# A sweep in float32 pieces over attention and two expert layers: filler matmuls left out, last tiles done by halves, a new order of work

## The edit

The filler matmuls, both those ahead of the list and the `x` words in it, are gone. The tile that ends the first layer of each block (tile 5) and the very last tile of the kernel are computed in two halves of 256 columns, in two PSUM banks: the first half is added by VectorE, and transposed or stored, while the second is computed. For tile 5 the down before it, whose sum it continues, is split in the same way. So such a tile takes twelve matmuls of 256 columns in place of six of 512. The list `FIRST` keeps its entries up to `a17` in their order (without the `x` words), is newly ordered from up 4 on, and now reaches to up 13, which a general step laid out before. `SECOND` is newly ordered, covers one up more, and holds the first transpose addition (`tT1*`) of the next block.

```diff
         FIRST = """
-            lq0 lk0 lk1 x5 s0 lq1 e0 lk2 load1.0 x2 s1 n0 e1 lk3 lq2 n1 lq3 lq4 x11 s2 t0 w1a.0 lv0 x2 t1 lk4 lq5 v0 e2 lg0 hA0 s3
...
-            load2.5 lo3.22 d2.1 lo3.21 a16 w1s.4 v17 d2.2 g17 a17 m4.1 gmax0 d3.3 m4.5 d3.4 gmax1 w1a.5 w1s.5 m4.2 m4.6 d3.5 m4.3
-            c4.11 c4.12 d3.0 m4.7 w2.4 lo4.11 gmax2 c4.22 lo4.12 d3.1 m4.4 c4.21 gmax3 lo4.22 lo4.21 load1.7 load2.6 gmax4 d3.2
...
+            a17 w2.4 w1a.5 m4.1 d3.3 gmax0 m4.5 d3.4 m4.2 d3.5 w1s.5 c4.11 m4.6 d3.0 lo4.11 load1.7 m4.3 c4.12 gmax1 gmax2 m4.7
+            c4.22 lo4.12 d3.1 m4.4 lo4.22 c4.21 lo4.21 d3.2 gmax3 rows0 gmax4 m5.1 m5.5 m5.2 c5.11 m5.6 load2.6 w1a.6 m5.3 c5.12
...
         SECOND = """
...
-            tT20 d0.2 lA0 hA1 tT40 hT0 lA1 turn.1 tT11 d1.2 d0.5 hA2 load1.6 tT21 tT41 lT0 hT1 turn.2 d1.5 lA2 tT12 l221 turn.5
...
+            lT0 tT12 m1.1 hT12 lT1 tT22 hT22 lT12 tT32 m1.2 lT22 m2.1 hT32 c1.11 l222 load1.6 m1.5 tT42 hT42 m1.6 m1.3 lT32 w1a.4
...
-        FIRST_UPS, SECOND_UPS, NEXT_UPS = 10, 3, 4
+        FIRST_UPS, SECOND_UPS, NEXT_UPS = 14, 4, 4
+        HALVES = (slice(0, D // 2), slice(D // 2, D))
+        halved = [(b * DOWNS + UPS_E - 1, JOINED[-1]) for b in range(NB)] + [(LAST_N, TILES[-1])]
+        first_half_bank = {x: 6 if x[0] == LAST_N else 7 for x in halved}
+        first_half_bank.update({(n - 1, t): 7 for n, t in halved[:-1]})
+
+        def d_parts(n, t):
+
+            if (n, t) in first_half_bank:
+                return list(zip(HALVES, (first_half_bank[n, t], d_home[n, t])))
+            return [(slice(0, D), d_home[n, t])]
...
+                if opens_sum(n, t):
+                    return
+                for part, bank in d_parts(n, t):
+                    first_half = (n, t) in halved and part.start == 0
+                    if first_half:
+                        dve.wait_ge(half_done, halved.index((n, t)) + 1)
+                    else:
+                        dve.wait_ge(y_done, place_of_tile[n, t])
+                    add_columns(n, t, part, banks[:, bank, part]).then_inc(half_added if first_half else acc_done, 1)
...
@@ -1025,10 +1046,6 @@
 
         @block.tensor
         def _(pe):
-            def keep_warm(times):
-                for _ in range(times):
-                    nc.tensor.matmul(banks[:, 3, 0:P], ones[:, :], ones[:, :], start=True, stop=True)
...
-                for ft in range(2):
-                    cols = slice(ft * D, (ft + 1) * D)
-                    a_hi, a_lo = h_sb[:, slot, HI, ft, tok], h_sb[:, slot, LO, ft, tok]
-                    nc.tensor.matmul(dst, a_hi, w2c[:, slot, HI, cols], start=first and ft == 0, stop=False, skip_group_check=True)
-                    nc.tensor.matmul(dst, a_hi, w2c[:, slot, LO, cols], start=False, stop=False, skip_group_check=True)
-                    last = nc.tensor.matmul(dst, a_lo, w2c[:, slot, HI, cols], start=False, stop=last_part and ft == 1, skip_group_check=True)
+                for part, bank in d_parts(n, t):
+                    dst = banks[:, bank, part]
+                    for ft in range(2):
+                        cols = slice(ft * D + part.start, ft * D + part.stop)
+                        a_hi, a_lo = h_sb[:, slot, HI, ft, tok], h_sb[:, slot, LO, ft, tok]
+                        nc.tensor.matmul(dst, a_hi, w2c[:, slot, HI, cols], start=first and ft == 0, stop=False, skip_group_check=True)
+                        nc.tensor.matmul(dst, a_hi, w2c[:, slot, LO, cols], start=False, stop=False, skip_group_check=True)
+                        last = nc.tensor.matmul(dst, a_lo, w2c[:, slot, HI, cols], start=False, stop=last_part and ft == 1, skip_group_check=True)
+                    if (n, t) in halved and part.start == 0:
+                        last.then_inc(half_done, 1)
                 last.then_inc(y_done, 1)
...
                 for kt in range(KT):
                     cols = slice(kt * P, (kt + 1) * P)
+                    if (n, t) in halved and cols.start == HALVES[1].start:
+                        pe.wait_ge(acc_done, added[n, t])
                     last = nc.tensor.transpose(turned_tile(b, t)[:, kt, :], tile_row(b, t)[:, cols], ident[:, :])
                 last.then_inc(acc_turned, 1)
 
-            pe.wait_ge(consts_ready, 1)
-            keep_warm(WARM)
             pe.wait_ge(consts_ready, 3)
```

More of the change, by code:

```diff
@@ L144, in build @@
         y_done, acc_done, stored = sem("y_done"), sem("acc_done"), sem("stored")
+        half_done, half_added = sem("half_done"), sem("half_added")
         block = ctx.enter_context(nc.Block())
@@ L279, in build @@
[L279 to L282, removed]
@@ L295, in build @@
[L295 to L298, removed]
+            lq0 lk0 lk1 s0 lq1 e0 lk2 load1.0 s1 n0 e1 lk3 lq2 n1 lq3 lq4 s2 t0 w1a.0 lv0 t1 lk4 lq5 v0 e2 lg0 hA0 s3 g0 e3 n2 n3
@@ new lines, in build @@
+            lv1 lv2 s4 lk5 a0 lk6 v1 lk7 w1s.0 g1 t2 e4 s5 a1 t3 n4 v2 load2.0 e5 n5 lq6 g2 lk8 s6 tT10 w2.0 lv3 a2 v3 lk9 g3 lq7
+            lA0 t4 tT20 lq8 t5 s7 lv4 e6 lq9 hA2 a3 load1.1 v4 lv5 lq10 lv6 n6 g4 hT20 tT11 tT21 hT11 load2.1 a4 load1.2 tT30 v5
+            lT11 tT41 g5 hT41 hA1 t6 tT40 tT12 lq11 h220 lq12 a5 tT32 lq13 tT22 s8 lA1 hT32 lA2 hT22 v6 hT21 lk10 e7 s9 lT21 hT10
+            lv7 lT10 m0.1 tT42 lT22 hT40 h222 lT41 e8 m0.2 lv8 lT32 l222 h221 lv9 g6 a6 hT12 lk11 tT31 lv10 l220 hT31 n7 m0.5 lT12
@@ new lines, in build @@
+            hT30 l221 lT20 c0.11 lT31 lT30 lT40 hT42 n8 lo0.11 load1.3 lq14 t7 m0.6 lq15 lk12 lk13 m0.3 c0.12 lT42 load2.2 e9 m0.7
+            c0.22 t8 lo0.12 v7 m0.4 lo0.22 lk14 d0.3 s10 w1a.1 c0.21 lk15 g7 w1s.1 lo0.21 load2.3 e10 d0.4 s11 lv11 n9 m1.1 d0.5
+            m1.5 w1a.2 a7 v8 m1.2 c1.11 m1.6 lo1.11 w1s.2 m1.3 m1.7 c1.12 t9 g8 e11 c1.22 lo1.12 d0.0 w2.1 lo1.22 a8 m1.4 w1a.3
+            c1.21 n10 lo1.21 d0.1 v9 s12 lv12 n11 m2.1 d0.2 m2.5 load2.4 lq16 m2.2 c2.11 d1.3 lk16 load1.4 lq17 w2.2 g9 m2.6 t10
@@ new lines, in build @@
+            a9 d1.4 s13 lo2.11 lk17 v10 e12 m2.3 e13 g10 c2.12 lv13 n12 d1.5 m2.7 a10 w1s.3 c2.22 lo2.12 t11 s14 n13 d1.0 load1.5
+            m2.4 t12 lo2.22 s15 e14 v11 d1.1 c2.21 g11 lv14 e15 t13 lv15 lo2.21 s16 a11 m3.1 n14 m3.5 v12 n15 m3.2 g12 e16 d1.2
+            a12 c3.11 v13 t14 d2.3 lv16 w1a.4 g13 m3.6 n16 t15 a13 v14 d2.4 g14 s17 lv17 t16 a14 v15 e17 lo3.11 m3.3 g15 n17 d2.5
+            m3.7 c3.12 a15 v16 lo3.12 c3.22 t17 load1.6 d2.0 m3.4 w2.3 c3.21 g16 load2.5 lo3.22 d2.1 lo3.21 a16 w1s.4 v17 d2.2 g17
@@ new lines, in build @@
+            a17 w2.4 w1a.5 m4.1 d3.3 gmax0 m4.5 d3.4 m4.2 d3.5 w1s.5 c4.11 m4.6 d3.0 lo4.11 load1.7 m4.3 c4.12 gmax1 gmax2 m4.7
+            c4.22 lo4.12 d3.1 m4.4 lo4.22 c4.21 lo4.21 d3.2 gmax3 rows0 gmax4 m5.1 m5.5 m5.2 c5.11 m5.6 load2.6 w1a.6 m5.3 c5.12
+            cols0 colsd0 d4.3 w2.5 d4.4 d4.5 m5.7 lo5.11 c5.22 rows1 lo5.12 d4.0 d4.1 lo5.22 load1.8 m5.4 d4.2 d5.3 c5.21 w1s.6
+            lo5.21 d5.4 d5.5 w1a.7 m6.1 d5.0 m6.5 w1s.7 colsd1 m6.2 c6.11 cols1 d5.1 m6.6 w2.6 m6.3 load2.7 m6.7 load1.9 rows2
@@ new lines, in build @@
+            cols2 lo6.11 c6.12 c6.22 colsd2 lo6.12 d5.2 m6.4 load2.8 m7.1 lo6.22 c6.21 m7.5 rows3 w1a.8 load2.9 d6.3 w1s.8 m7.2
+            cols3 lo6.21 colsd3 w2.7 c7.11 d6.4 lo7.11 m7.6 m7.3 rows4 m7.7 c7.12 c7.22 cols4 lo7.12 colsd4 w1a.9 lo7.22 d6.5
+            load1.10 m7.4 rows5 m8.1 c7.21 w1s.9 m8.5 m8.2 load2.10 d6.0 colsd5 cols5 c8.11 d6.1 rows6 d6.2 d7.3 m8.6 w2.8 cols6
+            colsd6 lo7.21 m8.3 lo8.11 rows7 c8.12 d7.4 d7.5 m8.7 c8.22 cols7 lo8.12 load2.11 colsd7 w1a.10 scale0 d7.0 m8.4 d7.1
@@ new lines, in build @@
+            m9.1 lo8.22 d7.2 scale1 scale2 m9.5 load1.11 scale3 load2.12 c8.21 m9.2 w2.9 c9.11 m9.6 lo8.21 scale4 m9.3 scale5
+            load1.12 d8.3 merge3 lo9.11 c9.12 d8.4 d8.5 w1s.10 m9.7 c9.22 lo9.12 merge4 d8.0 lo9.22 d8.1 m9.4 c9.21 w1a.11 d8.2
+            m10.1 m10.5 lo9.21 w1s.11 d9.3 m10.2 c10.11 m10.6 m10.3 m10.7 lo10.11 d9.4 d9.5 w2.10 c10.12 merge5 load1.13 c10.22
+            d9.0 w1a.12 lo10.12 d9.1 merge0 lo10.22 m10.4 d9.2 m11.1 d10.3 m11.5 m11.2 m11.6 c10.21 m11.3 w2.11 c11.11 m11.7
@@ new lines, in build @@
+            lo10.21 c11.12 lo11.11 c11.22 d10.4 d10.5 d10.0 lo11.12 m11.4 w1s.12 m12.1 lo11.22 m12.5 w1a.13 c11.21 m12.2 c12.11
+            d10.1 lo11.21 load1.14 load1.15 d10.2 w1s.13 m12.6 w2.12 m12.3 load2.13 d11.3 lo12.11 m12.7 c12.12 c12.22 d11.4 w1a.14
+            w1s.14 d11.5 d11.0 m12.4 c12.21 load2.14 m13.1 lo12.12 lo12.22 m13.5 w1a.15 w1s.15 m13.2 d11.1 lo12.21 d11.2 d12.3
+            c13.11 d12.4 m13.6 m13.3 load1.16 w2.13 d12.5 lo13.11 c13.12 m13.7 d12.0 c13.22 d12.1 d12.2 m13.4 lo13.12 lo13.22
@@ L299, in build @@
+            c13.21 load2.15 merge1 lo13.21 load1.17 merge2
         """
         SECOND = """
-            w2.1 m0.1 m0.5 d0.0 m0.2 w1a.2 m0.6 c0.11 w1s.2 m0.3 lo0.11 m0.7 c0.12 lo0.12 c0.22 d0.3 d0.1 lo0.22 m0.4 c0.21
-            load1.4 hA0 d0.4 lo0.21 d1.0 d1.3 turn.0 d1.4 h220 tT30 w1a.3 turn.3 l220 d1.1 tT10 turn.4 h221 load1.5 tT31 w1s.3
```

(74 more changed lines are left out.)

16 lines of the change are left out of this document (removed).

## The computation

```python
scores = scale * q_c @ k_c.T          # per head, in chunks of 64 positions
x = softmax(scores) @ v_c             # -> x: [2304, 512]
# first layer: 8 experts of width 1024
logits = x @ w_gate; P = exp(logits - logits.max())
for _ in range(8):
    P /= P.sum(1) + 1e-9; P /= P.sum(0) + 1e-9; P *= N / E
x = sum(P[:, e:e+1] * (relu(x @ w1[e]) @ w2[e]) for e in range(E))
# second layer: width 768
h = maximum(maximum(x @ m_w1, x @ m_w2), x @ m_w3)
out = h @ m_w_out
```

## Where the time went without the edit

| what | value |
|---|---|
| median of 3 runs | 1882.58 us (1880.82 to 1883.13) |
| the profiled execution, its own time | 1882.9 us |
| its span in the trace | 1881.1 us |
| TensorE (PE) busy | 1865.2 us, 99% |
| GpSimd / VectorE / ScalarE busy | 1213.5 / 1062.9 / 779.9 us |
| granted TensorE clock, mean | 1.0 |
| DMA moved | 146.58 MB, mean 78 GB/s |
| PE's share of the chain that ended last | 95% |

### Its profile

One profiled execution on the slowest core, in us unless ns is written; L12 is line 12 of the kernel. 1 busy time (PEld: TensorE's weight loads), 2 busy tenths in 40 slices (PEclk: granted clock), 3 DMA queues, 4 the chain that ended last, 5 costly groups with the idle time before them and its releaser, 6 DMA issues.

```text
span 1881.1 us, 28855 instructions
## 1 busy us (share of the span) xinstructions
PE 1865.2 (99%) x10553; PEld 1670.8 (89%) x10553; DVE 1062.9 (57%) x1766; ACT 779.9 (41%) x1424; POOL 1213.5 (65%) x1234
## 2 busy tenths in 40 slices
PE   9999999999999999999999999999999999999999
PEld 8888888888898998888888888899888888888898
DVE  7647855555556665555555555666555555555655
ACT  5544343333345444333333333554433333333442
POOL 5746576666666967666666666786666666666583
PEclk9999999999999999999999999999999999999999
DMA  8431222222222222222222222323122222222210
GB/s 269 158 101 50 76 86 72 68 68 68 68 68 90 68 86 82 66 67 71 64 73 66 70 68 65 101 68 102 56 68 68 68 68 68 68 68 68 79 46 34
DMA packets 111163, 146.58 MB, mean 78 GB/s; under 512 B 5552, under 2 KB 74672, under 8 KB 110768
## 3 DMA queue, kind: packets, MB, share of 16 engines
q1 hardware_dynamic: 111024, 144.74, 24.6%
HBM read 136.86 MB, written 7.86 MB: 77 GB/s over the span
## 4 chain that ended last, share of the span: by engine, by line
PE 95%; DVE 3%; issue 1%; POOL 1%; ACT 0%; DVEq 0%; ACTq 0%; POOLq 0%
PE banks L1122 16%; PE banks L1123 15%; PE banks L1124 15%; PE banks L1146 15%; PE banks L1145 15%; PE banks L1144 15%; PE banks L1049 1%; PE banks L1030 1%; PE banks L1064 1%; PE banks L1036 0%; PE banks L1160 0%; PE banks L1073 0%; DVE t_sum L848 0%; DVE m_sb L912 0%; DVE xc L855 0%
## 5 line engine op out<-in xcount | busy, mean ns | idle before, releaser
L941 DVE SCALAR_TENSOR_TENSOR acc<-banks,prob,acc 128x512 f32<-128x512 f32 x507 | 380.6, 751 | 508.1 <-PE banks L1146 507.7
L1122 PE MATMUL banks<-xc,w1c 128*128 128x384 f32 x1594 | 537.0, 337 | 2.6 <-DVE xc L855 1.0
L1123 PE MATMUL banks<-xc,w1c 128*128 128x384 f32 x1594 | 536.6, 337 | 0.0
L1124 PE MATMUL banks<-xc,w1c 128*128 128x384 f32 x1594 | 534.1, 335 | 0.0
L648 POOL TENSOR_TENSOR w1c<-w_sum,w1c 128x512 fp32r<-128x512 f32 x246 | 315.0, 1302 | 296.9 <-ACT w1c L707 296.8
L1146 PE MATMUL banks<-w2c,h_sb 128*128 128x512 f32 x1260 | 499.6, 396 | 0.0
L1144 PE MATMUL banks<-w2c,h_sb 128*128 128x512 f32 x1260 | 494.4, 392 | 3.5 <-DVE h_sb L917 1.6
L1145 PE MATMUL banks<-w2c,h_sb 128*128 128x512 f32 x1260 | 497.0, 394 | 0.0
L654 POOL TENSOR_TENSOR w2c<-raw,w2c 128x512 fp32r<-128x512 f32 x210 | 268.0, 1298 | 272.4 <-ACT w2c L713 272.4
L757 ACT ACTIVATE h_sb<-banks 128x384 fp32r<-128x384 f32 x384 | 188.2, 491 | 612.8 <-DVE banks L873 212.4
L1122 PEld LDWEIGHTS banks<-xc,w1c 128*128 128x128 f32 x1594 | 299.3, 188 | 38.1 <-DVE banks L879 3.5
(11 more groups left out here) (102 smaller groups left out, 1661.5 us busy)
## 6 DMA issues: line engine op xcount, KB each, us to landing
raw<-in_moe_w SPq DMA_DIRECT2D x219, 512.0 KB, 4.2
q_t<-in_q SPq DMA_DIRECT2D x18, 256.0 KB, 5.3
k_t<-in_k SPq DMA_DIRECT2D x18, 256.0 KB, 5.3
rows_v<-in_v SPq DMA_DIRECT2D x18, 256.0 KB, 4.7
raw<-in_moe_w_out SPq DMA_DIRECT2D x9, 512.0 KB, 4.8
out<-acc SPq DMA_DIRECT2D x18, 256.0 KB, 4.6
x_dram<-x_ring SPq DMA_DIRECT2D x12, 256.0 KB, 4.1
xr<-x_dram SPq DMA_DIRECT2D x2, 1536.0 KB, 7.3
```

Of the source, the lines that this page charges most:

```text
L941: ins = nc.vector.scalar_tensor_tensor(row, y, prob[:, m, e:e + 1], row, ALU.mult, ALU.add)
L1122: nc.tensor.matmul(dst, w_hi, xs[:, kt, HI, :], start=opens and kt == 0, stop=False, skip_group_check=True)
L1123: nc.tensor.matmul(dst, w_hi, xs[:, kt, LO, :], start=False, stop=False, skip_group_check=True)
L1124: last = nc.tensor.matmul(dst, w_lo, xs[:, kt, HI, :], start=False, stop=kt == 1, skip_group_check=True)
```

## On the chip

Run time stayed within half a per cent, down by 0.15%.

| what | before | changed |
|---|---|---|
| median of 22 runs each | 1883.07 us (1880.82 to 1884.73) | 1880.20 us (1877.66 to 1882.66) |
| ratio, 95% interval | | 0.9985 (0.9979 to 0.9992) |
| the profiled execution, its own time | 1882.9 us | 1878.67 us |
| its span in the trace | 1881.1 us | 1876.9 us |

The change makes the kernel 2.9 us faster; the interval of the ratio says 1.5 to 4.0 us. The two traced executions differ by a little more, 4.2 us.

What follows compares the result with a forecast made beforehand. PE, busy 1865.2 of 1881.1 us, was taken to bound the kernel. The terms +1 - 1.5 - 2.5 - 0.5 + 1.5 = -2 us gave 1880.5 us, range 1874.5 to 1886.5.

Steps and rivals of the forecast that it cites:

- fillers gone: Attention's start: 3 us won without fillers ahead of ready work, 3 to 4 us lost at lower pace; net 1 us slower.
- halves at the three passages: Last transposes at the passages: about 0.5 us goes from each of three waits for an addition, 1.5 us in all.
- new order: From up 4: wins the 1.5 us wait for w2c and parts of those for gate's sums and h_sb, 2.5 us.
- end: Kernel's end: half an addition, some 0.35 us of 0.69, and a shorter store save 0.5 us.
- short matmuls: Seven tile products with twelve short matmuls instead of six, at an estimated 0.2 us each, cost 1.5 us.
- The strongest rival: Attention's start: PE at about half pace, stage up to 46 us grows some 8 us, 1888 us; slower by over 0.2%: 0.17.

## Review

### Why the prediction was right

The forecast was 1880.5 us and no change over 0.2%; measured were 1880.2 us, 2.9 us (0.15%) less than before. That it came within 0.3 us is in part luck: two terms of the sum were too large by about 1 us each, in opposite directions, and a third came out larger than forecast and mostly in another place.

| term | forecast | measured |
|---|---|---|
| fillers gone | +1 us (3 won, 4 lost) | +0.2 us (-1.3 to +2.1), left out alone |
| halves at the three passages | -1.5 us | about -0.6 us in the traces |
| new order | -2.5 us | -3.7 us (-5.3 to -2.1) for the passage's order alone, nothing measurable for that of ups 4 to 13 |
| end | -0.5 us | -0.5 us in the trace |
| short matmuls | +1.5 us | +0.4 us in the trace, in part contained in the halves' -0.6 |

**The main cause: the order of work at the passage to the second layer.** With this order alone put into the kernel before, it took 1880.82 us against 1884.56 (3.7 us less, interval 2.1 to 5.3), as much as the whole change won or more. One place in the list makes a good part of it: with only the first tile of one down moved behind the product that follows it, at each passage, the time fell by 1.6 us (1882.20 against 1883.76, interval -0.2 to 3.2). PE used to reach this down while VectorE was still subtracting into h_sb. PE's timeline of the kernel before (start, length, line) at the first passage, and then VectorE's:

```profile
612.00 0.34 PE L1124 MATMUL banks<-xc,w1c 128*128 128x384 f32 x1
612.77 0.47 PE L1144 MATMUL banks<-w2c,h_sb 128*128 128x512 f32 x1 [0.44 <-DVE h_sb L917]
```

```profile
610.87 0.55 DVE L912 TENSOR_TENSOR m_sb<-banks,m_sb 128x384 f32<-128x384 f32 x1
611.56 2.97 DVE L917 TENSOR_TENSOR h_sb<-m_sb,h_sb 128x384 fp32r<-128x384 f32 x3
```

PE's last product matmul before the down starts at 612.00 us, and the next, at 0.17 us intervals, could start at 612.17. The down starts at 612.77, 0.6 us later: VectorE begins three more subtractions into h_sb, of some 1 us each, only at 611.56, and the down needs the first of them. The product behind the down takes 1.04 us and needs none. The same gap is 0.67 and 0.85 us at the other two passages. With the tile moved, the waits for h_sb sum to 0.2 us in place of 1.6. The rest of the new order's gain was not taken apart by runs; its traces show the first product of the second layer 0.41 us behind the first of the last transposes in place of 0.75.

**The fillers: right, in kind and nearly in size.** The prediction had 3 us won because real work no longer stands behind fillers, 3 to 4 us lost to the lower clock, net 1 us slower. Left out alone they changed nothing that can be measured (1884.76 against 1884.56, interval -1.3 to +2.1). The two parts show when its executions are sorted by their mean granted clock: the only one at 1.000 took 1880.37 us, 2.5 us less than the like ones of the kernel before (1882.84), and the eight at 0.997 or 0.995 took 5.0 us more than that one in the median. The prediction saw the loss at the start alone, though; the clock also fell twice later in the trace, and in most executions of the kernel before the mean clock was below 1.000 in spite of the fillers; these are 2.1 to 2.2 us longer in the median than the others. Stretches of 2 us of the changed kernel (length, busy, granted clock, DMA share, GB/s):

```profile
4.00:6.00 2.00, 1.84 (x32) 1.00 0.99 327
...
12.00:14.00 2.00, 2.00 (x12) 0.50 1.07 337
...
30.00:32.00 2.00, 0.88 (x21) 1.00 0.58 183
32.00:34.00 2.00, 0.98 (x34) 1.00 0.04 12
...
36.00:38.00 2.00, 2.00 (x60) 0.50 0.00 0
...
42.00:44.00 2.00, 0.36 (x2) 1.00 1.01 345
44.00:46.00 2.00, 0.69 (x2) 0.77 0.78 286
46.00:48.00 2.00, 2.00 (x8) 0.50 0.00 0
```

The first scores now run at 4.2 us in place of 6.7, the third group, which waits for q_t, at 10.5 in place of 12.1, and the fourth at 14.7 in place of 15.7, so 1.0 us is won by then. After the wait for q_t PE runs at 0.50, that is 1.2 GHz where 1.00 is 2.4. It falls to 0.50 two more times, near 35 and near 45 us, after stretches in which PE had little to do (less than 1 us of 2 busy from 30 to 34, and 0.36 and 0.69 us of 2 from 42 to 46). Up 1 stands 1.0 us later than in the traced execution of the kernel before, in which the clock happened to hold. The Trainium skill, in "TensorE: Matmul & The Clock Gate", section "What's actually happening", gives these two levels and none between, the lower one after idling; by that rule, the trace agrees, and values such as 0.77 are means over a fall or a rise. The strongest rival, half pace through most of the attention's start and 8 us lost, didn't come in the median: the clock rose again each time within some 4 us.

**The halves at the passage: the step that was most in error.** The prediction took 0.5 us off each of three waits of the last transposes, 1.5 us in all. The waits did shorten, from 2.5 to 1.1 us in sum, but the time followed only in part. The kernel before, then the changed one, PE's timeline (start, length, line) around the last transposes of the first passage:

```profile
584.78 0.40 PE L1146 MATMUL banks<-w2c,h_sb 128*128 128x512 f32 x1
586.02 0.66 PE L1160 MATMUL banks<-ident,acc 128*128 128x128 f32 x4 [0.84 <-DVE acc L941]
586.77 0.41 PE L1122 MATMUL banks<-xc,w1c 128*128 128x384 f32 x1
```

```profile
585.42 0.28 PE L1164 MATMUL banks<-w2c,h_sb 128*128 128x256 f32 x1
586.07 0.83 PE L1186 MATMUL banks<-ident,acc 128*128 128x128 f32 x4 [0.37 <-DVE acc L963]
586.71 0.41 PE L1139 MATMUL banks<-xc,w1c 128*128 128x384 f32 x1
```

From the last down matmul to the first transpose it was 1.24 us and is 0.65 us. But from the first transpose to the first product (L1122, now L1139) it was 0.75 us and is 0.64, and the four transposes take 0.83 us in place of 0.66, since two of them wait for the second half. Two kernels with the new passage and the fillers in, one with whole tiles and one with halves, show it with the same order at the passages (they differ besides only in the order of ups 4 to 13): from the last tile's first matmul to the first transpose it is 2.49 and 2.06 us, from there to the first product 0.41 and 0.69, in sum 2.90 and 2.75: 0.15 us won in place of 0.5, and 0.24 us at each of the other two passages. With the halves put into the kernel before alone the same stretch shrank from 3.23 to 3.05 us: its transposes waited 0.7 us in place of 2.5, but the product behind them then waited for its operand on VectorE (0.3 us at each passage). So the step that was wrong is to price the wait that goes, and not what comes behind it: PE is held again in the middle of the transposes, for the second half, and VectorE still has to make the operands after it has added. Of 1.5 us about 0.6 were won, and that the median of this kernel fell by 1.4 us (interval -0.2 to +3.1) can't decide between the two.

**The price of the short matmuls: mis-sized.** Twelve of 256 columns in place of six of 512 were estimated at 0.2 us more for each of seven tiles, 1.5 us in all. The changed kernel starts one every 0.12 us, so a tile takes 1.44 us in place of 1.39 (six at 0.231), 0.05 us more, and seven tiles cost 0.4 us. This error of 1.1 us made up for the one of 0.9 us on the halves. The Trainium skill, "TensorE: Matmul & The Clock Gate", section "Back-to-back issue gap", gives a formula for the isolated gap, from which 109 ns for 256 columns and 216 ns for 512 can be estimated; the trace has 120 and 231, and doesn't show the shorter sustained figure of 131 ns that the section has for 512.

**The new order: about right in size, mostly wrong in place.** The prediction gave it 2.5 us, out of the waits for w2c (1.5 us) and the gate's sums (part of 1.1 us), which lie in ups 4 to 13, and of part of the 1.6 us for h_sb, which lie at the passages. In ups 4 to 13 the wait of 1.5 us for w2c went, but the gate's sums wait 1.4 us in place of 1.1 and `acc` 1.0 in place of 0.3; that order alone took 1884.98 us against 1884.56. At the passages the order won 3.7 us, more than all the waits that the prediction had listed there for it.

**The end: right.** It was to win 0.5 us. The chain that ended last in the changed kernel (start, length, what):

```profile
1874.17 0.13 PE banks L1164
...
1874.33 0.42 DVE acc L956
```

The last addition takes 0.42 us in place of 0.69, and from its start to the end of the span it is 2.6 us in place of 3.1. The store of the half was issued behind it; stores of 128 KB land after 1.8 us in the median, where those of whole tiles take 4.4.

So -2.9 us is roughly: nothing measurable from the fillers and from the order of ups 4 to 13, some 3.7 us won by the passage's order, 0.5 us by the end and some tenths by the halves; that is more than was measured for the whole. The four parts run alone sum to 4.9 us by their ratios against the 2.9 of the whole; each part's interval is 1.7 us wide to either side, so this difference isn't resolved.

### What to carry to other kernels

In a kernel whose main engine is 99% busy, read each remaining gap for what releases it, and look for the next piece of work that doesn't need it: one tile moved behind a product of 1.04 us removed three waits of 1.6 us in sum, and brought up one of 0.2 us further on. Splitting a tile to hand over its first half early wins only what the consumer's own chain doesn't take back, so measure from the split work to the first work of the next stage, not the wait itself. Fillers that are to keep an engine's clock up delay the work behind them: here 56 of them changed the median by nothing that can be measured, since, as far as the executions show, they cost about what the clock gave back. The last one ran at 36 us, ahead of the idle stretch at 44 us behind which the clock fell most often; no run put fillers there, so whether that pays is open.

### What the runs showed of the hardware

The fillers don't keep the clock up behind the idle stretch at 44 us. Two stretches of the kernel before:

```profile
44.00:46.00 2.00, 0.76 (x4) 1.00 1.05 320
46.00:48.00 2.00, 2.00 (x15) 1.00 0.51 183
```

In this execution the clock held; in the five other traces with the same fillers it fell to 0.50 somewhere between 46 and 50 us, and up 1 came 1.7 to 2.7 us later than here. The mean clocks of the executions say the same of the kernel before: it was 1.000 in 4 of 33 and in 5 of 21 of them, and these are 2.2 and 2.1 us shorter in the median than the others. So whether it falls varies between executions of the same kernel, and a comparison of two single traces is uncertain by that much: the marks of this study are to be read as differences along one kernel, not against zero. Without fillers the spread of executions was wider: 7.6 us over 11 executions with them left out alone, against 4.0 us over 33 of the kernel before, and 1.5 us over 11 with them put back into the changed kernel. But the halves alone, with fillers in, spread over 5.5 us, so the fillers are not all that sets it.
